# One classical up projection instead of two in the domain layer: round 1 goes to the seven-product form

**Trace summary.** The page is one execution under the profiler, slowest core; times in us unless marked ns, Lnnn a source line. Parts: engine busy times, 40 slices in busy tenths (PEclk is TensorE's granted clock), DMA queues, the critical chain, the costliest instruction groups (busy, mean ns, idle before and its releaser), DMA issues.

```text
span 703.6 us, 13086 instructions
## 1 busy us (share of the span) xinstructions
PE 669.9 (95%) x4656; PEld 604.4 (86%) x4657; DVE 465.2 (66%) x1161; ACT 306.5 (44%) x768; POOL 282.1 (40%) x273
## 2 busy tenths in 40 slices
PE   5899999878999999999999999999999999999996
PEld 5677777668999999999999899889988998899885
DVE  4677877656688888867665666566656664665463
ACT  2777777605677766745231233133313231333120
POOL 4656666435222222204604532453255325522514
PEclk9999999989999999999999999999999999999998
DMA  7827344336777777740101200120121002200003
GB/s 196 233 52 197 94 134 113 140 107 187 244 249 241 252 262 224 239 129 2 61 0 61 61 31 31 61 60 31 31 61 61 31 31 61 61 28 3 1 1 134
DMA packets 54859, 73.73 MB, mean 105 GB/s; under 512 B 33936, under 2 KB 33936, under 8 KB 54288
## 3 DMA queue, kind: packets, MB, share of 16 engines
q1 hardware_dynamic: 53040, 66.58, 31.3%
q0 software_dynamic: 1584, 5.15, 2.0%
q10 hardware_dynamic: 176, 1.22, 0.5%
HBM read 65.38 MB, written 7.55 MB: 104 GB/s over the span
## 4 chain that ended last, share of the span: by engine, by line
PE 87%; POOL 3%; issue 2%; DMA 2%; SPq 2%; DVE 2%; ACT 1%; POOLq 0%; ACTq 0%; DVEq 0%
PE wide L1602 26%; PE bank L1572 16%; PE wide L1465 6%; PE wide L1572 6%; PE bank L1451 6%; PE bank L1387 5%; PE bank L1369 4%; PE wide L1321 4%; PE wide L1467 3%; PE bank L1453 3%; PE bank L1526 2%; PE bank L1352 2%; DMA stages<-in_moe_w 1%; POOL x_slots L597 1%; PE wide L1526 1%
## 5 line engine op out<-in xcount | busy, mean ns | idle before, releaser
L1262 DVE SCALAR_TENSOR_TENSOR acc<-wide,p,acc 128x512 f32<-128x512 f32 x135 | 101.4, 751 | 72.6 <-PE wide L1602 72.6
L581 POOL TENSOR_TENSOR bias<-cum_bc,cum_col 64x64 f32<-64x64 f32 (+4 forms) x80 | 56.8, 718 | 43.1 <-ACT probs L717 35.3
L650 POOL TENSOR_TENSOR wr1l<-stages,wr1h 128x1024 fp32r<-128x1024 f32 x8 | 19.2, 2400 | 103.4 <-ACT wr1h L792 103.4
L650 POOL TENSOR_TENSOR wr0l<-stages,wr0h 128x1024 fp32r<-128x1024 f32 x7 | 16.8, 2400 | 101.3 <-ACT wr0h L792 101.3
L1602 PE MATMUL wide<-wr0h,hT0l 128*128 128x512 f32 x144 | 56.1, 390 | 0.0
L1602 PE MATMUL wide<-wr0h,hT0h 128*128 128x512 f32 x144 | 56.1, 390 | 0.0
L1602 PE MATMUL wide<-wr1h,hT1l 128*128 128x512 f32 x144 | 56.1, 390 | 0.0
L1602 PE MATMUL wide<-wr1h,hT1h 128*128 128x512 f32 x144 | 56.1, 390 | 0.0
L1602 PE MATMUL wide<-wr0l,hT0h 128*128 128x512 f32 x144 | 56.0, 389 | 0.0
L1602 PE MATMUL wide<-wr1l,hT1h 128*128 128x512 f32 x144 | 56.0, 389 | 0.0
L956 DVE CUSTOM_DVE_ANT_0 bias<-wide,bias 64x64 f32<-64x64 f32 (+4 forms) x80 | 38.6, 484 | 21.0 <-POOL bias L581 12.5
(11 more groups left out here) (319 smaller groups left out, 2182.8 us busy)
## 6 DMA issues: line engine op xcount, KB each, us to landing
stages<-in_moe_w SPq DMA_DIRECT2D x96, 512.0 KB, 4.2
cum_bc<-cum_dram SPq DMA_DIRECT2D x3, 1152.0 KB, 8.8
x_rows<-x_slots SPq DMA_DIRECT2D x7, 384.0 KB, 4.5
q_nat<-in_q SPq DMA_DIRECT2D x16, 128.0 KB, 2.9
k_nat<-in_k SPq DMA_DIRECT2D x16, 128.0 KB, 3.7
v_nat<-in_v SPq DMA_DIRECT2D x16, 128.0 KB, 2.7
cum_bc<-cum_dram ACTq DMA_DIRECT2D x1, 1152.0 KB, 7.2
x_dram<-x_nat SPq DMA_DIRECT2D x1, 1024.0 KB, 6.0
```

The lines of the kernel that those rows point to most:

```text
L581: g.tensor_tensor(bias[u % BIASES][0:R, 0:K], cum_bc[0:R, bass.ds((4 * odd + 2 * pl + hh) * S, K)], cum_col[0:R, i, bass.ds(it * 4 + (2 * ...
L650: g.tensor_tensor(wr[r % 2][1][:, W2AT:ROUND_W], stage[slot], wr[r % 2][0][:, W2AT:ROUND_W].bitcast(F32), ALU.subtract).then_inc(m["w2_lo" ...
L1262: ins = ve.scalar_tensor_tensor(out=acc[:, t, :], in0=y, scalar=p_, in1=acc[:, t, :], op0=ALU.mult, op1=ALU.add)
```

**Starting point.**

| | before |
|---|---|
| time, median of 3 runs (range) | 704.22 us (702.9 to 705.88) |
| profiled execution: time, span | 705.37 us, 703.6 us |
| TensorE busy | 669.9 us (95%) |
| VectorE busy | 465.2 us (66%) |
| GpSimd busy | 282.1 us (40%) |
| ScalarE busy | 306.5 us (44%) |
| last expert tile's last matmul ends, up(0) starts | 315.2 us, 317.07 us |
| granted TensorE clock, mean | 0.99 |

**Task.**

```python
def _moe2_ref(x, domain_probs, w1, w2):        # x: 1152 x 512, E = 4 domains, F = 1024
    p = domain_probs / (domain_probs.sum(-1, keepdims=True) + 1e-09)
    out = np.zeros((N, D))
    for e in range(E):
        h = np.maximum(x @ w1[e], 0.0)         # up projection
        out += p[:, e:e + 1] * (h @ w2[e])     # down projection
    return out
```

**Change tried.**

`PLAIN` becomes 1, so that only round 0's up projection is classical, and `plain_up` goes. Round 1's seven products wait one by one for their parts of the weights, token sums and free banks (`strassen_up`). The token sums and their high and low parts move ahead of and between the evictions of round 0; the last token sum goes into the evictions of round 1. GpSimd makes only half of `x_sum` first, then the weight sums of round 1, then the other half. Round 1's first weights get their high part after the last expert tile, no longer inside it.

```diff
--- before.py
+++ after.py
@@ -46,7 +46,7 @@
 TILES = N // P
 QUAD = KF // 2
 ROUNDS = E2 * QUAD
-PLAIN = 2
+PLAIN = 1
 HALF_N = N // 2
 SEVENTH = N // 4
 BLOCK = 2 * P
@@ -169,7 +169,7 @@
 
         acc = sb("acc", [P, N // P, DM], F32)
         spare = sb("spare", [P, 6, SEVENTH], F32)
-        p1, u2s, u3 = ([spare[:, 2 * i + x, :] for x in range(2)] for i in range(3))
+        p1, u2s, u3 = ([spare[:, 2 * i + x, :] for x in range(2)] for i in (2, 1, 0))
 
         wide = [ctx.enter_context(nc.psum_tensor(f"wide{i}", [P, 1024], F32)) for i in range(2)]
         bank = [ctx.enter_context(nc.psum_tensor(f"bank{i}", [P, 512], F32)) for i in range(4)]
@@ -608,12 +608,10 @@
             for e in range(E1 - 1):
                 split_lo_last(e + 1, (e + 1) % 2, DVE_PIECES)
 
-            def x_sums():
-
-                pool.wait_ge(m["x2_lo"], E1 * 2)
-                for h in (1, 0):
-                    hi, lo = (x2T[c][:, 2:4, h * HALF_N:(h + 1) * HALF_N].bitcast(F32) for c in range(2))
-                    g.tensor_tensor(x_sum[:, h, :, :], hi, lo, ALU.add).then_inc(m["x_summed"], 1)
+            def x_sums(h):
+
+                hi, lo = (x2T[c][:, 2:4, h * HALF_N:(h + 1) * HALF_N].bitcast(F32) for c in range(2))
+                g.tensor_tensor(x_sum[:, h, :, :], hi, lo, ALU.add).then_inc(m["x_summed"], 1)
 
             def first_low(r):
 
@@ -652,10 +650,12 @@
                 pool.wait_ge(m["w2_lo"], r + 1)
                 pool.sem_inc(lo_done[slot], 1)
 
-            x_sums()
-            second_low(1)
-            for r in range(2, ROUNDS):
+            pool.wait_ge(m["x2_lo"], E1 * 2)
+            x_sums(1)
+            for r in range(1, ROUNDS):
                 first_low(r)
+                if r == 1:
+                    x_sums(0)
                 second_low(r)
 
             pool.wait_ge(m["token_ready"], 1)
@@ -773,17 +773,19 @@
                 act.wait_ge(m[more + "h1_sum"], t * KF + (ft + 1))
                 sc.activation(h1T[:, ft % (LAG + 1), 0, :], up_bank(ft)[:, 0:TOK], ACT.Relu).then_inc(m[more + "h1_hi"], 1)
 
-            def first_high(r):
+            def first_high(r, parts=(True, True)):
 
                 slot, before_ = piece_slot(r, 0)
                 act.wait_ge(stage_full[slot], 32 * E1 + 16 * (before_ + 1))
                 if r < PLAIN:
                     sc.activation(wr[r % 2][0][:, 0:PIECE], stage[slot], ACT.Copy).then_inc(m["w1_hi"], 1)
                     return
-                sc.activation(wr[r % 2][0][:, 0:3 * BLOCK], stage[slot][:, 0:3 * BLOCK], ACT.Copy).then_inc(m["w1_hi"], 1)
-                act.wait_ge(m["s_step"], strassen(r) * 4 + 4)
-                sc.activation(wr[r % 2][0][:, 3 * BLOCK:7 * BLOCK], s_sum[:, :, :].rearrange("p a b -> p (a b)"),
-                              ACT.Copy).then_inc(m["w1_hi"], 1)
+                if parts[0]:
+                    sc.activation(wr[r % 2][0][:, 0:3 * BLOCK], stage[slot][:, 0:3 * BLOCK], ACT.Copy).then_inc(m["w1_hi"], 1)
+                if parts[1]:
+                    act.wait_ge(m["s_step"], strassen(r) * 4 + 4)
+                    sc.activation(wr[r % 2][0][:, 3 * BLOCK:7 * BLOCK], s_sum[:, :, :].rearrange("p a b -> p (a b)"),
+                                  ACT.Copy).then_inc(m["w1_hi"], 1)
 
             def second_high(r):
 
@@ -802,8 +804,8 @@
                         h1_high(t, ft - 1, more)
                     if split is not None and ft > 0:
                         split_hi(*split, ft - 1)
-                    if last and not more and ft in (2, 4, 6):
-                        (first_high, second_high, first_high)[ft // 2 - 1]((ft - 2) // 4)
+                    if last and not more and ft in (2, 4):
+                        (first_high, second_high)[ft // 2 - 1](0)
                 h1_high(t, KF - 1, more)
                 if not last:
                     x_hi(t + 1)
@@ -858,17 +860,21 @@
                 act.wait_ge(m["t_step"], n + 1)
                 sc.activation(tX[0][:, k, :, :], x2_block(k), ACT.Copy).then_inc(m["t_hi"], 1)
 
-            T_HIGHS = {2: 0, 3: 1, 5: 2, 6: 3}
+            T_HIGHS = {0: 1, 1: 2}
 
             def t_work(n):
                 if n in T_HIGHS:
                     t_high(T_HIGHS[n])
+                if n == 2:
+                    first_high(PLAIN, (False, True))
 
             def strassen_highs(r):
 
                 for x in range(2):
                     act.wait_ge(m["prod"], product_done(r, 1, x))
                     sc.activation(p1[x], UP[x][:, 0:SEVENTH], ACT.Copy).then_inc(m["p1_ready"], 1)
+                if r == PLAIN:
+                    t_high(3)
                 for which, bk, ready in ((22, None, "c22_ready"), (11, 0, None), (12, 4, "c12_ready"), (21, 2, "c21_ready")):
                     for x in range(2):
                         if ready is not None:
@@ -878,11 +884,10 @@
                         sc.activation(quarter(r, 0, which, x), u3[x] if bk is None else UP[bk + x][:, 0:SEVENTH],
                                       ACT.Relu).then_inc(m["h2_hi"], 1)
 
+            t_high(0)
+            first_high(1, (True, False))
             plain_highs(0, t_work)
-            second_high(1)
-            plain_highs(1, t_work)
-            first_high(2)
-            for r in range(1, ROUNDS):
+            for r in range(0, ROUNDS):
                 if r + 1 < ROUNDS:
                     strassen_highs(r + 1)
                     second_high(r + 1)
@@ -1113,7 +1118,7 @@
                         h1_low(t, ft - 1, more)
                     if split is not None and ft > 0 and (ft - 1) % 4 < DVE_PIECES:
                         split_lo(*split, ft - 1)
-                    if last and not more and ft in (3, 5, 7):
+                    if last and not more and ft in (3, 5):
                         early_low((ft - 3) // 2)
                 h1_low(t, KF - 1, more)
                 if not last:
@@ -1205,11 +1210,10 @@
                 ve.tensor_tensor(tX[1][:, k, :, :], x2_block(k), tX[0][:, k, :, :].bitcast(F32),
                                  ALU.subtract).then_inc(m["t_lo"], 1)
 
-            T_WORK = {0: (t_sum, 0), 1: (t_sum, 1), 2: (t_sum, 2), 3: (t_low, 0), 4: (t_sum, 3), 5: (t_low, 1), 7: (t_low, 2), 8: (t_low, 3)}
+            T_WORK = {0: ((t_sum, 2), (t_low, 0)), 1: ((t_low, 2),), 2: ((t_low, 1),)}
 
             def t_work(n):
-                if n in T_WORK:
-                    what, which = T_WORK[n]
+                for what, which in T_WORK.get(n, ()):
                     what(which)
 
             def strassen_lows(r):
@@ -1219,11 +1223,17 @@
                     dve.wait_ge(m["p1_ready"], n + x + 1)
                     dve.wait_ge(m["prod"], product_done(r, 6, x))
                     ve.tensor_tensor(u2s[x], UP[2 + x][:, 0:SEVENTH], p1[x], ALU.add).then_inc(m["u2_ready"], 1)
+                if r == PLAIN:
+                    t_sum(3)
+                    dve.wait_ge(m["t_step"], 4)
                 for x in range(2):
                     dve.wait_ge(m["prod"], product_done(r, 7, x))
                     ve.tensor_tensor(u3[x], UP[2 + x][:, 0:SEVENTH], p1[x], ALU.add).then_inc(m["u3_ready"], 1)
                     dve.wait_ge(m["u3_ready"], n + x + 1)
                     ve.tensor_tensor(u3[x], UP[4 + x][:, 0:SEVENTH], u3[x], ALU.add).then_inc(m["c22_ready"], 1)
+
+                if r == PLAIN:
+                    t_low(3)
 
                 def low(which, x, source):
                     dve.wait_ge(m["h2_hi"], quarter_done(r, which, x))
@@ -1262,8 +1272,10 @@
                         ins = ve.scalar_tensor_tensor(out=acc[:, t, :], in0=y, scalar=p_, in1=acc[:, t, :], op0=ALU.mult, op1=ALU.add)
                     ins.then_inc(m["y2_added"], 1)
 
+            t_sum(0)
+            t_sum(1)
             plain_lows(0, t_work)
-            plain_lows(1, t_work)
+            strassen_lows(1)
             dve.wait_ge(m["p2_step"], 5)
             dve.wait_ge(m["t_lo"], 4)
             add_y(0)
@@ -1547,17 +1559,6 @@
                         last = plain_matmul(0, n, kk, 2, False, kk == KD - 1)
                     last.then_inc(m["prod"], 1)
 
-            def plain_up(r):
-
-                pe.wait_ge(m["w1_lo"], r + 1)
-                for n in range(2 * CHUNKS):
-                    if r > 0:
-                        pe.wait_ge(m["h2_lo"], h2s(r - 1) + n + 1)
-                    for kk in range(KD):
-                        for i in range(len(PASSES)):
-                            last = plain_matmul(r, n, kk, i, kk == 0 and i == 0, kk == KD - 1 and i == 2)
-                    last.then_inc(m["prod"], 1)
-
             def product(r, which, x):
 
                 at, bk = {1: (0, 0), 2: (1, 0), 3: (6, 4), 4: (2, 2), 5: (3, 4), 6: (4, 2), 7: (5, 2)}[which]
@@ -1576,12 +1577,17 @@
             def strassen_up(r):
 
                 n = strassen(r) * 2
-                pe.wait_ge(m["w1_lo"], w1s(r + 1))
-                pe.wait_ge(m["h2_lo"], h2s(r))
-                if r == PLAIN:
-                    pe.wait_ge(m["t_lo"], 4)
```

(12 more changed lines are left out.)

**Estimate beforehand.** TensorE was taken to bound the domain layer and to wait for nothing there. Gain -1.3, stalls +4 and eviction wait +0.8 us sum to +3.5 us, taken as +3.0 us: 707.2 us, range 703.8 to 709.2 us.

**Outcome.** The edit hardly moved the run time (+0.42%).

| | before | after |
|---|---|---|
| time, median of 22 runs each (range) | 705.4 us (702.61 to 707.5) | 707.34 us (705.23 to 711.56) |
| ratio after / before, 95% interval | | 1.0042 (1.0026 to 1.0057) |
| profiled execution: time, span | 705.37 us, 703.6 us | 710.14 us, 708.4 us |
| busy: TensorE, VectorE, ScalarE, GpSimd | 669.9, 465.2, 306.5, 282.1 us | 672.1, 467.4, 308.6, 292.3 us |

The changed kernel is slower: by 0.42%, about 3.0 us (1.8 to 4.0), if one goes by the ratio, and by 1.94 us if one goes by the two medians. A single time scatters by a few us, so a trace is read here by one stretch: from the first matmul of up(0) to the first of up(2). It holds up(0), up(1) and down(0), all that the change touches. It lasts 37.32 us before (317.07 to 354.39) and 40.97 us after (318.21 to 359.18), 3.65 us more.

The account below looks back on a forecast made before the run.

Parts of the forecast that it names:

- The gain is at most 1.3 us.: In up(1): seven products take 11.1 us against a classical up's 12.5 us; gain at most 1.3 us, under 0.2%.
- The two engines' times add, and product 6 starts about 4 us late.: In up(1): VectorE and GpSimd exclude each other; product 6's parts ready about 335.4, not 331.4 us; about 4 us of stalls.
- The last token low part delays the evictions, and down(0) waits once, 0.8 us.: At down(0): the fourth token low part delays VectorE's evictions by 1.2 us; down(0) waits once, about 0.8 us.
- As parts of it may overlap, I take +3.0 us.: Whole kernel: the summed +3.5 us was lowered to +3.0 us because its parts may overlap.
- the sum of +3.5 us: Whole kernel: -1.3 us of gain, +4 us of stalls and +0.8 us of waiting in down(0).
- If the engines share better, about 703 us.: Up(0) and up(1): sums ready in time, only 1.3 us of gain left, about 703 us; no chance of its own.

**Why the prediction was right.**

**The main cause of the result.** The change trades 1.3 us of matmul work for 4.0 us of waiting before and inside up(1) and 1.0 us in and behind down(0); from the first matmul of up(0) to the first of up(2) (the stretch) the traces show 3.65 us more, and the ratio of the times, 1.0042, stands for 3.0 us (1.8 to 4.0). The waiting arises because VectorE (token sums and low parts) and GpSimd (weight sums and low parts) exclude each other when both read two operands from SBUF: three of GpSimd's four sums of 256 columns took 1.74 to 1.86 us beside VectorE's token work, and one 0.74. The change puts both lists into the 13 us of up(0). With only VectorE's token work cut to one eighth of its columns, the waits were gone and the stretch fell from 40.97 to 36.11 us; with only GpSimd's weight work cut so, it fell to 37.03 us.

**"The gain is at most 1.3 us."** Right. A classical up projection takes 12.5 us from its first matmul to that of the next part, a seven-product one without waits 11.15 us.

**"The two engines' times add, and product 6 starts about 4 us late."** Right, in mechanism and size. Measured from the start of up(0), the first half of x_sum was forecast to end at 5.6 us and ended at 5.5; product 6, the first to need token sums, was forecast at 18.3 us and started at 18.03. The waits show 1.9 us before product 1 and 1.5 us before product 6; with the refilling of TensorE around them, up(0) and up(1) together took 27.70 us where the order without these waits (round 1's weight work moved into the last expert tile, half of x_sum made late) takes 23.73, so they cost 3.97 us.

**"The last token low part delays the evictions, and down(0) waits once, 0.8 us."** Right. The wait cost 0.6 us, and with the last token sum and low part alone cut to one eighth it was gone and the stretch 0.89 us shorter. Not foreseen were about 0.3 us behind down(0): round 2's weights come later too, since GpSimd's list for them starts only after round 1's evictions. Together they make the 0.99 us by which down(0) grew.

**"As parts of it may overlap, I take +3.0 us."** The step without a basis. The terms did not overlap: the sum of +3.5 us was nearer to the +3.65 us of the traces than the reduced one. That the time came out at 707.34 us beside the forecast 707.2 is in part luck: the median of the kernel before had been 704.22 us in three runs and is 705.4 in 22, so that the medians differ by 1.94 us and not by 3.0. The mechanism is confirmed by the waits in the traces, and not by the closeness of the two times.

**"If the engines share better, about 703 us."** This did not happen as such, but an order that keeps them apart exists. With round 1's weight work moved into the last expert tile, and the second half of x_sum held back until VectorE's token parts are made, the same `PLAIN = 1` takes 0.9983 of the kernel before (0.9967 to 1.0000), and its stretch is 37.00 us against 37.32 (the stretch accounts for 0.05 of the 0.17%; the rest lies within the interval). The bound of 1.3 us on the gain holds for this too: the best stretch with all work kept was 36.65 us, 0.7 us or 0.1% of the kernel, which is below what the runs resolve.

**The waits by product** did their part: with one wait for everything the stretch was 44.02 us, 3.05 us longer. Of these 1.6 us are product 1, which no longer runs while the second weight part is made, and 1.4 us are TensorE's clock, halved after 5.3 us of idle time; filling that time with unused matmuls brought the stretch to 42.61 us.

Two further orders, with token parts moved into VectorE's gaps, kept 0.2 and 0.4 us in down(0) above its 12.28 us of before, for different reasons. In the first, up(2) still started only 0.14 us after GpSimd's last low part of its weights. In the second those weights came early, but GpSimd's low part of round 1's down weights, moved ahead to make that possible, collided with VectorE's low parts of hidden values, and a pair of these took 1.53 us instead of 1.05. These two readings rest on the traces; neither was tested by a run of its own. What stays open is whether any order of this work is faster than the kernel before: no interval here excludes that the two are equal.

**What to carry to other kernels.**

Before work is moved under a shorter cover, add up the two-operand SBUF work of VectorE and GpSimd in that stretch as if one engine did it all; evictions from PSUM don't belong to that sum, but low parts made from copies in SBUF do. If it doesn't fit, move one engine's list to where the other reads PSUM or is idle, and hold back what is not urgent: here a wait added to GpSimd shortened the stretch by 2.3 us. Where the bounding engine already waits for nothing, the gain is capped by the work removed (1.3 of 705 us here); the new waits cost 5.0 us.

**What the runs showed of the hardware.**

- When VectorE and GpSimd both have two-operand SBUF work queued, they alternate operation by operation: three of GpSimd's four 256-column sums took 1.74 to 1.86 us, one 0.74. Short operations lose most in proportion: a 32-column addition (0.25 us) took 1.41 us.
- Whoever comes first is served first, whatever is urgent: a second 2.7 us addition of GpSimd, taken up right behind the first, stretched a token sum of VectorE from 1.36 to 3.74 us.
- Evictions of VectorE with one operand in PSUM weren't held: `hT0l` of 384 columns took 0.55 us with and without GpSimd beside it. A pair of low parts that reads both operands from SBUF took 1.53 us beside GpSimd, 1.05 without.
- TensorE's clock stayed at 1.00 through two idle times of 1.95 and 1.52 us with 1.6 us of matmuls between them, and fell to 0.50 for the 3 us behind one idle time of 5.3 us, which cost 1.4 us.
